# The rounding of the next head's q on VectorE in place of ScalarE, in the rounds of attention alone

## The edit

In rounds 1 to 8 the rounding of the next head's q leaves ScalarE's step and is the last operation of VectorE's step of the same number (the second, in round 1 the third). It waits for the same semaphores and counts up the same one. In round 0 and in rounds after 8 ScalarE keeps it.

```diff
+        def dve_round_q(dve, n):
+            dve.wait_ge(q_loaded, (n + 1) * DMA)
+            need(dve, s_done, (n - 1) * NT)
+            dve.tensor_scalar(q2[:, n % 2, 0:S], q_raw[:], lower[:, 0:1], None, ALU.mult).then_inc(q_hi_done, 1)
...
-            if t == (2 if n == 1 else 1) and n + 1 < BH:
+            if t == 1 and n + 1 < BH and (n < 1 or n > H):
                 act_round_q(act, n + 1)
...
+            if 1 <= n <= H and t == (2 if n == 1 else 1):
+                dve_round_q(dve, n + 1)
             if between:
                 between()
```

## The computation

```python
scores = scale * np.matmul(q, k.transpose(0, 1, 3, 2)) + bias      # (B, H, S, S)
attn = np.exp(scores - np.max(scores, axis=-1, keepdims=True))
attn = attn / (np.sum(attn, axis=-1, keepdims=True) + 1e-09)
x = np.matmul(attn, v).transpose(0, 2, 1, 3).reshape(B * S, H * D)
r = np.maximum(x @ w_in, 0.0)
x = (s * (r * r) + b) @ w_out
h = x @ w2_in
return (h - np.tanh(h)) @ w2_out
```

## The kernel as it stood

| what | before |
|---|---|
| median of 3 runs (lowest to highest) | 1058.12 us (1058.11 to 1059.92) |
| profiled execution: its own time | 1059.78 us |
| profiled execution: span | 1058.0 us |
| TensorE busy (matmul) over the span | 97% |
| VectorE / ScalarE / GpSimd busy over the span | 63% / 68% / 68% |
| 110 to 130 us (rounds alone): TensorE busy | 19.40 of 20 us |
| 110 to 130 us: VectorE / ScalarE / GpSimd busy | 17.59 / 18.04 / 15.77 of 20 us |

### Profiler output for the unedited kernel

How to read it: one execution, slowest core, us unless ns; L and a number is a source line. 1 busy time by engine, 2 the same in 40 slices (tenths; PEclk the granted TensorE clock), 3 DMA queues, 4 the chain that set the end, 5 groups by cost and what they waited for, 6 DMA issues and landing times.

```text
span 1058.0 us, 16682 instructions
## 1 busy us (share of the span) xinstructions
PE 1024.1 (97%) x5586; PEld 875.1 (83%) x5586; DVE 666.4 (63%) x1162; ACT 724.2 (68%) x1447; POOL 715.8 (68%) x662
## 2 busy tenths in 40 slices
PE   6689999999999999999999999999999999999998
PEld 2168887888888888888888888888888999989998
DVE  7978878754776367546765575457637617495172
ACT  8979888766877578667776687667636547275470
POOL 1047895877777767786778577767679676765751
PEclk9999999999999999999999999999999999999999
DMA  5788868799879968898799589976643414223111
GB/s 179 259 261 263 265 208 214 178 264 240 190 180 242 271 151 197 229 231 207 187 224 280 162 198 224 227 208 160 151 159 119 137 45 143 67 71 119 50 41 60
DMA packets 193311, 192.08 MB, mean 182 GB/s; under 512 B 131133, under 2 KB 132714, under 8 KB 193226
## 3 DMA queue, kind: packets, MB, share of 16 engines
q1 hardware_dynamic: 193082, 190.94, 67.3%
q10 hardware_dynamic: 144, 0.07, 0.0%
HBM read 144.73 MB, written 15.71 MB: 152 GB/s over the span
## 4 chain that ended last, share of the span: by engine, by line
PE 86%; ACT 6%; DVE 4%; issue 2%; POOL 1%; DMA 1%; SPq 0%; POOLq 0%; ACTq 0%; DVEq 0%
PE ps_f L1054 16%; PE ps_f L1056 16%; PE ps_f L1055 16%; PE ps_o L655 3%; ACT x_raw L440 3%; PE ps_o L658 2%; PE ps_s L699 2%; PE ps_s L700 2%; PE ps_t L699 1%; PE ps_t L700 1%; PE ps_o L674 1%; PE ps_o L1378 1%; PE ps_s L1378 1%; PE ps_s L1377 1%; PE ps_o L1377 1%
## 5 line engine op out<-in xcount | busy, mean ns | idle before, releaser
L1011 POOL TENSOR_TENSOR wl<-w_raw,wh 128x512 fp32r<-128x512 f32 x190 | 249.6, 1314 | 128.8 <-ACT wh L1004 128.3
L1054 PE MATMUL ps_f<-gh,wh 128*128 128x512 f32 x384 | 156.2, 407 | 0.0
L1054 PE MATMUL ps_f<-xh,wh 128*128 128x512 f32 x384 | 153.5, 400 | 1.5 <-DVE g_buf L1114 1.0
L1056 PE MATMUL ps_f<-gh,wl 128*128 128x512 f32 x384 | 150.6, 392 | 0.0
L1056 PE MATMUL ps_f<-xh,wl 128*128 128x512 f32 x384 | 149.9, 390 | 0.0
L1055 PE MATMUL ps_f<-gl,wh 128*128 128x512 f32 x384 | 149.8, 390 | 0.0
L1055 PE MATMUL ps_f<-xl,wh 128*128 128x512 f32 x384 | 149.7, 390 | 0.0
L1004 ACT ACTIVATE wh<-w_raw 128x512 fp32r<-128x512 f32 x190 | 117.8, 622 | 9.1 <-PE ps_f L1056 8.8
L1241 POOL TENSOR_TENSOR wl<-w_raw,wh 128x512 fp32r<-128x512 f32 x56 | 82.7, 1482 | 54.6 <-ACT wh L1232 54.6
L807 POOL CAST pth<-p_t 128x576 fp32r<-128x576 f16 x115 | 95.1, 827 | 2.0 <-DMA p_t<-planes 1.4
L1054 PEld LDWEIGHTS ps_f<-xh,wh 128*128 128x128 f32 x384 | 72.6, 189 | 15.9 <-DVE g_buf L1114 1.2
(11 more groups left out here) (256 smaller groups left out, 2834.0 us busy)
## 6 DMA issues: line engine op xcount, KB each, us to landing
bias_t<-bias_flat SPq DMA_DIRECT2D x128, 288.0 KB, 3.9
w_raw<-in_w_out SPq DMA_DIRECT2D x48, 512.0 KB, 3.7
w_raw<-in_w_in SPq DMA_DIRECT2D x47, 512.0 KB, 3.8
bias_flat<-stage SPq DMA_DIRECT2D x36, 295.5 KB, 2.3
k_raw<-in_kt SPq DMA_DIRECT2D x32, 288.0 KB, 3.9
q_raw<-in_qt SPq DMA_DIRECT2D x32, 288.0 KB, 3.6
s_buf<-in_wq SPq DMA_DIRECT2D x8, 1024.0 KB, 5.5
w_raw<-in_wy SPq DMA_DIRECT2D x32, 256.0 KB, 2.7
```

The source lines that it names most:

```text
L1011: pool.tensor_tensor(wl[:, b % RING, :, :], raw_block(b), wh[:, b % RING, :, :].bitcast(F32), ALU.subtract).then_inc(w_lo_done, 1)
L1054: pe.matmul(acc, hi, rhs_h[:, k0 + kk, 0:T], start=(first and kk == 0), stop=False)
L1056: mm = pe.matmul(acc, lo, rhs_h[:, k0 + kk, 0:T], start=False, stop=(last and kk == 3))
```

## A guess before measuring

The prediction took TensorE, paced together with VectorE, to bound the rounds. Added VectorE work of 3.8 us less 1.0 us of GpSimd waits gave +2.8 us and a forecast of 1060.7 us, range 1057.8 to 1062.8.

## Measured

The kernel now needs 0.64% more time.

The changed kernel takes 1065.55 us (median of 4 runs, 1063.98 to 1066.54), the kernel before 1058.86 us: a ratio of 1.0064, interval 1.0051 to 1.0076. It is 6.7 us slower. The profiled execution took 1066.54 us with a span of 1064.7 us.

The account below looks back on a forecast made before the run.

Parts of the forecast that it names:

- what bounds: In the rounds TensorE sets the pace with VectorE; work between VectorE's head copy and scores' operation lands on TensorE's path.
- GpSimd's credit: Rounds 3, 5 and 7: GpSimd's chain starts 0.9 us earlier, so TensorE's three waits for the values' rest go, 1.0 us.
- Seven rounds at 0.51 give 3.6 us: VectorE's added 128x576 tensor_scalar just ahead of the scores' operation costs 0.51 us in each of seven rounds, 3.6 us.
- Earlier than ScalarE: Second step of round 7: VectorE would have q at about 128.9, ScalarE had it at 129.81.
- contention: Could add to VectorE's new operation: one group of the same instruction took 0.79 us at a smaller size.
- The 0.2 us that the forecast put on round 1: In round 1 the operation comes a step later, ahead of a VectorE wait; its cost was estimated at 0.2 us.

## Looking back

### Why the direction was right and the size wrong

The main cause of the 6.7 us: in the even rounds (a round is one head's five steps) VectorE, which runs its program in order and which TensorE waits for, is held at the new operation for 1.4 to 2.0 us instead of 0.52 us, by the load of q that has not landed (2.26 us in rounds 4, 6 and 8 together) and by GpSimd's work on k (1.06 us). With VectorE rounding q in the odd rounds alone the kernel lost 1.4 us, in the even rounds alone 5.5 us; there the load made nearly the whole hold (waits of 0.51, 0.80 and 2.46 us).

**Right: what bounds.** The forecast said that TensorE waits for what VectorE does between its copy of the finished head and the operation that takes the scores out of PSUM. In the changed kernel TensorE waited 5.9 us in six rounds for that scores' operation, a wait that the kernel before does not show, and what the rounds lost stayed to the end: 911.45 us behind the last copy before, 911.19 us after.

**Right: GpSimd's credit.** The forecast took off 1.0 us, since GpSimd gets q 0.9 us earlier and TensorE no longer waits for the rest of v, which GpSimd makes behind q. That wait has gone. With the odd rounds alone the stretch from round 3 to 7 grew by 0.40 us, which is two operations of 0.52 us less two waits of 0.33 us. Singly the operations cost 0.43 and 0.45 us and the credit was 0.27 and 0.21, so two small errors cancel in it.

**Wrong: "Seven rounds at 0.51 give 3.6 us".** The forecast put half a microsecond on each round in which VectorE rounds q just ahead of the scores. The term is mis-sized. Wait and operation took 0.52 us in rounds 3, 5 and 7, but 1.44, 1.47 and 1.97 us in rounds 4, 6 and 8: 3.3 us more than half a microsecond each. The step that failed is the reading of one odd round for all. "Earlier than ScalarE" was counted as a gain of GpSimd's alone, and not held against what q's rounding itself needs:

- In round 8 ScalarE came to q at 138.90 us, 5.6 us behind the start of its load's issue (133.28). VectorE came at 141.50, 4.3 us behind (137.20), and stood until 142.94. ScalarE comes later and has slack: with VectorE on the odd rounds alone it once waited 0.23 us for q, and TensorE's matmuls waited for nothing there. VectorE has none: its wait of 1.45 us in round 8 became a stand of TensorE of 1.79.
- Before, GpSimd began the rest of k in round 4 at 101.34 us, 1.05 us behind the end of VectorE's copy. The change starts GpSimd's chain earlier in the odd round, and so the rest of k began at 100.67, ahead of VectorE, which was free at 100.96. The operation then can't go on until GpSimd is done: with q loaded in time it took 1.62 us and ended 0.31 us behind GpSimd's. The gain on GpSimd's side moved its work under the new operation.

The timeline of the kernel before, rounds 4 and 8:

```profile
99.58 0.71 DVE L926 COPY x_raw<-ps_o 64x576 f32<-64x576 f32 x1
...
101.34 1.43 POOL L280 TENSOR_TENSOR k2l<-k_raw,k2h 128x576 fp32r<-128x576 f32 x1
...
133.28 0.59 SPq L249 DMA_DIRECT2D q_raw<-in_qt  x1
...
138.90 0.77 ACT L266 ACTIVATE q<-q_raw,lower 128x576 fp32r<-128x576 f32 x1
```

The issue of the same load in the changed kernel:

```profile
137.20 0.58 SPq L249 DMA_DIRECT2D q_raw<-in_qt  x1
```

The two holds lie over each other. A form of the operation that also writes a row sum takes 0.80 us wherever it stands, also in the middle of GpSimd's 1.42 us: GpSimd doesn't hold it. With the load issued two steps earlier and nothing else the changed kernel was still 6.4 us over before, with only that form 7.3 us, with both 4.1 us. Over the rounds 3 to 7, where the earlier load costs the kernel before nothing, it is the same: 3.27 us over before for the changed kernel, 3.45 with the earlier load, 4.67 with that form, 2.44 with both.

The Trainium skill has both sides of this. "VectorE: DVE Perf Modes", section "Mode 2×_2P", says that a tensor_scalar with one SBUF tensor streams it through both read ports, two results a cycle even in fp32; "SBUF — State Buffer", section "Who interferes with whom", says that the second port pair is shared with GpSimd under an exclusive lock held for the whole instruction, that whoever is first blocks the other, and that the form which writes its accumulator stays out of it. The runs agree in the main: 0.52 against 0.80 us, 1.62 us behind GpSimd, 0.80 us beside it. That whoever is first blocks the other is shown in one direction only, with GpSimd first: with VectorE ahead GpSimd's 1.42 us became 1.54, but it was 1.51 also where GpSimd itself was first. And the held operation ended 0.31 us behind GpSimd's, less than its own 0.52, so a complete block is not shown. The forecast named contention and put nothing into the sum for it.

**Missed, in part: the clock.** While VectorE stood in round 8, TensorE was idle for 1.79 us; then its granted clock was 0.52 for 3.3 us, the level of 1.2 GHz, with 15 matmuls where the next 2.4 us had 20. From the copy of round 8 to that of round 9 the changed kernel lost 3.02 us with a hold of 1.97 us; with the load earlier it lost 1.36 us with a hold of 1.62 us and no fall of the clock. The hold explains 0.35 us of the difference of 1.66, so some 1.3 us of this execution are put down to the clock. Two more executions fit this: with the even rounds alone round 8 lost 2.80 us with a hold of 2.98 and a full clock; with the earlier load and the row-sum form round 7 lost 2.88 us with a hold of 1.67, and there the clock fell to 0.50. It is not in every execution, nor does every stand bring it: of the four runs of the changed kernel the two with a mean clock of 0.997 took 1066.5 us, those with 0.998 and 1.000 took 1064.0 and 1064.6 us, still 5 to 6 us over before; and with the even rounds alone TensorE stood 2.6 us in round 8 at an unbroken 1.00.

**The sum.** From the copy of round 2 to that of round 9: seven operations of 0.52 us (3.64) less 1.0 for GpSimd, plus 3.3 for the holds of the even rounds and 1.3 for the clock make 7.2 us; the trace has 7.16. The first two are the forecast's; the last two, 4.6 us, it lacked, and the holds are the larger part of them. The 0.2 us that the forecast put on round 1 do not show: the copy of round 2 starts 0.2 us earlier than before. The forecast's time is also 0.2 us below its own sum (1058.1 and 2.8 make 1060.9, not 1060.7), which changes nothing here.

**Open.** How the late load and GpSimd share the loss in the whole time isn't settled finely: the kernel before with the earlier load alone lost 3.4 us (1.0015 to 1.0049), of which the profiled execution shows 2.2 in round 8, where VectorE stood behind a small store. The rounds 3 to 7, where that load's place cost nothing, carry the comparison. An earlier load with VectorE's short form and GpSimd's work on k moved out of its way was not tried.

### What to carry to other kernels

An operation that goes from an engine with slack to an engine that sets the pace also takes its waits along: compare the moment at which the new engine arrives with the landing of the operand's load, in every kind of round and not in one. Before a one-input SBUF operation is put on VectorE, look at what GpSimd runs at that moment; the form with the best time alone (0.52 us) was the worse one beside it (1.62 us), and one of 0.80 us was better once the load lay ready. Of two holds that lie over each other the profile shows less than each would cost alone: take both away before you judge either.

### What the runs showed of the hardware

- VectorE's hold by GpSimd appears as a longer instruction (1.62 us instead of 0.52), not as idle time; the wait for a load appears as idle time. A mean of 649 ns over eight instructions hid that.
- A TensorE stand of 1.79 us (changed kernel) was followed by 3.3 us at a granted clock of 0.52, and one of 1.60 us (earlier load and row-sum form) by 3 us at 0.50, while stands of 1.76 us (row-sum form alone, round 4) and of 2.6 us (even rounds alone, round 8) left it at 1.00. So the length of the stand alone does not decide; what does is open.
- Moving one load of 288 KB two steps ahead in the kernel before made it 0.32% slower and its runs uneven (1058.64 to 1065.27 us).
